# One program for attention and two expert stages, in place of three blocks with barriers between them

## The chip, the cores and the metric

The kernel runs on one core of one Trainium2 chip. The metric is device time in microseconds (us), the median of three runs; lower is better.

## The reference, cut to what matters

```python
# attention: batch 4, heads 8, sequence 768, head size 64, 4 sinks, window 128
scores = scale * np.matmul(q, k.transpose(0, 1, 3, 2))
scores = np.where(is_sink | in_window, scores, -1e9)
x = softmax(scores) @ v                     # -> 3072 rows of 512
# then twice, with 8 experts each, D = 512, F = 1024 (the second with a bias by modality)
logits = x @ w_gate                         # + modality_bias[modality_id] in the second
expert_idx = np.argmax(logits, axis=1)
for e in range(E):
    mask = expert_idx == e
    h = np.maximum(x[mask] @ w1[e], 0.0)
    out[mask] = gate_w[mask, None] * (h @ w2[e])
```

## The kernel before

Attention produces 24 tiles of 128 rows, and GpSimd scatters each row by an indirect DMA into the part of a DRAM buffer that belongs to its expert. Each expert stage walks over such tiles of 128 rows of one expert; TensorE multiplies in three fp32r passes (high by high, high by low, low by high). Each expert's rows are padded with 128 rows of zeros, and VectorE computes a small table (which tile belongs to which expert, where its rows begin) in two parts: part 1 behind the last tile of the stage in front, part 2 at the start of the stage. Attention, stage 1 and stage 2 are three blocks, and all engines meet at a barrier where a block ends. SyncE issues the first 3 paddings at the end of the part in front, GpSimd the other 5 at the start of the stage. SyncE loads the rows of tile 0 when expert 0's padding has landed, and those of tile 1 when the table and all paddings are there; TensorE runs 20 small matmuls ahead of the first transpose.

Of the kernel before, what the change touches and what calls it, by code (L numbers as in the profile page):

```python
# [26 lines left out]
P = 128  # L27
# [46 lines left out]
    0, 1, 2, 8, 40, 72, 104, 136, 168)  # L74
NTAB = 184
WARMUP = 16
PART1_LEVELS = 7
SP_PADS = 3
POOL_PIECE = 6
KNOWN = 5  # L80

# [35 lines left out]
def attention(nc, block, sb, ps, sem, cst, dram, stream, carry):  # L117
# [181 lines left out]
    def _(pe):  # L299
# [87 lines left out]
        def gate(g, b):  # L387
            pe.wait_ge(oT_ready, b * NBLK + (g + 1))
            if has(b, 4 * g + 7):
                pe.wait_ge(sink_ready, b * NBLK + (g + 2))  # L390
            for k in range(PAIRS):
                mm = pe.matmul(logits_wide, oT[:, k, :], gate_wide[:, k, :],
                               start=(k == 0), stop=(k == PAIRS - 1), skip_group_check=True)
            mm.then_inc(logits_ready, 1)
# [23 lines left out]
        def step(s, b):  # L418
            if has(b, s):
                scores(s, b)  # L420
            if s % 4 == 1 and has(b, s - 10):
                rank((s - 10) // 4, b)
            if has(b, s - 2):
                turn(s - 2, b)
            if s % 2 == 1 and has(b, s - 4):
                weigh(s - 5, b)
            if s % 4 == 0 and has(b, s - 5):
                turn_rows((s - 5) // 4, b)
            if s % 4 == 2 and has(b, s - 7):
                gate((s - 7) // 4, b)  # L430

        walk(pe, step)

# [93 lines left out]
    def _(dve):  # L527
# [146 lines left out]
        split_q(0, 0)  # L674
        dve.wait_ge(dram["const_loaded"][0], 16)
        walk(dve, step)
        dve.wait_ge(rank_ready, TILES + 1)
        for half in range(2):
            last = nc.vector.tensor_copy(carry[0:1, half * E:(half + 1) * E], ranks_ps[0:1, :])
        last.then_inc(place_own, 1)  # L680
        dve.wait_ge(place_own, 2)
        note_ends(nc, dve, dram, carry, 1, pos_ready, TILES)
        tables(nc, dve, dram, cst, carry, 1, dram["work"], 1)


    pool_steps = sem("pool_steps")

    @block.gpsimd
    def _(pool):
        nc.gpsimd.memset(dram["zeros"], 0.0).then_inc(dram["zeros_ready"], 1)  # L690
        nc.gpsimd.memset(vsink_raw, 0.0).then_inc(vsink_zero, 1)

        pay = cst("pay").rearrange("p (g w) -> p g w", w=PAY)

        def scatter(g, b):
            pool.wait_ge(x_ready, b * NBLK + (g + 1))
            if isinstance(b, int) and b == 0 and g == 0:
                pool.wait_ge(dve_own, 5)
            tile = b * NBLK + g
            pool.sem_inc(pool_steps, 1)  # L700
            for cols in (slice(0, 1), slice(2, PAY)):
                last = nc.gpsimd.tensor_copy(xrow[:, g % 3, D + cols.start:D + cols.stop],
                                             pay[:, bass.ds(tile, 1), cols].rearrange("p a w -> p (a w)"))
            last.then_inc(pay_ready, 1)
            pool.wait_ge(pay_ready, b * NBLK + (g + 1))
            pool.wait_ge(pos_ready, b * NBLK + (g + 1))
            pool.sem_inc(pool_steps, 1)
            pool.indirect_dma_start(
                out=dram["bucket1"], out_offset=bass.IndirectOffsetOnAxis(ap=position[:, g % 3:g % 3 + 1], axis=0),
                in_=xrow[:, g % 3, :], in_offset=None).then_inc(scattered[g % 3], 16)  # L710

        def gather_sinks(g, b):

            pool.wait_ge(probs_ready, b * STEPS + 4 * g + 4)
            if has(b, 4 * g - 1):
                pool.wait_ge(sink_turned, b * NBLK + g)
            pool.sem_inc(pool_steps, 1)
            nc.gpsimd.tensor_copy(psink[:, :, :, :], probs[:, g % 2, :, P:SIDE].unsqueeze(1)
                                  .broadcast_to([P, 3, H, NSINK])).then_inc(sink_gathered, 1)

        def place_sinks(b):

            if isinstance(b, int):
                pool.wait_ge(vsink_split, 1)
            else:
                pool.wait_ge(out_ready, b * NBLK)
            pool.sem_inc(pool_steps, 1)
            nc.gpsimd.tensor_copy(vsink_now[:, :], vsink[:, bass.ds(b, 1), :].rearrange("p a n -> p (a n)"))\
              .then_inc(vsink_placed, 1)

        def split_k(j, b):
            keys, keys_hi, keys_lo = keys_of(j)
            pool.wait_ge(k_rounded, b * QSTEPS + (j // 2 + 1))
            pool.sem_inc(pool_steps, 1)
            nc.gpsimd.tensor_tensor(keys_lo, keys, keys_hi.bitcast(F32), ALU.subtract).then_inc(k_split, 1)

        def step(s, b):
            if s % 4 == 3 and has(b, s):
                gather_sinks((s - 3) // 4, b)
            if s % 2 == 1 and has(b, s + 3):  # L740
                split_k(s + 3, b)
            if s == 4 and has(b, s):
                place_sinks(b)
            if s % 4 == 2 and has(b, s - 11):
                scatter((s - 11) // 4, b)

        for j in range(0, PAIRS, 2):
            split_k(j, 0)
        walk(pool, step)
        for side in scattered:  # L750
            pool.wait_ge(side, 16 * TILES // 3)


def choose_expert(nc, dve, own, logits, small, score, onehot, descend, gmax_ready, onehot_ready):
# [99 lines left out]
    return eng.value_load(tab[0:1, bass.ds(at, 1)], min_val=0, max_val=high)  # L854


def note_ends(nc, dve, dram, carry, stage, placed, rows):

    dve.wait_ge(dram["first_known"][stage - 1], 1)
    first = dve.value_load(dram["first"][stage - 1], min_val=0, max_val=E - 1)  # L860
    dve.wait_ge(placed, rows)
    nc.vector.tensor_copy(dram["ends"][stage - 1], carry[0:1, bass.ds(first, E)]).then_inc(dram["ends_known"][stage - 1], 1)

# [12 lines left out]
def experts(nc, block, stage, sem, cst, dram, stream, carry_in, carry_out, bufs):  # L876
# [33 lines left out]
    def first_rows(eng):  # L910

        eng.wait_ge(dram["first_known"][stage - 1], 1)
        eng.wait_ge(padded_first, 16)
        return eng.value_load(dram["first"][stage - 1], min_val=0, max_val=E - 1) * BUCKET

    def first_index(eng):

# [55 lines left out]
    def _(pe):  # L973
# [3 lines left out]
            mm.then_inc(x_turned, 1)  # L977


        for i in range(WARMUP // 2 + 2):  # L980
            pe.matmul(h_ps[:, 0, 0:P], ident, ident, start=True, stop=True, skip_group_check=True)
        pe.wait_ge(x_loaded, 16)
        turn_x()

# [151 lines left out]
    def _(dve):  # L1136
# [6 lines left out]
                                    xhi[:, :, :].rearrange("p c n -> p (c n)").bitcast(F32), ALU.subtract)\  # L1143
              .then_inc(x_lo, 1)

        tables(nc, dve, dram, cst, carry_in, stage, dram["work"], 2)
        keep_xlo(0)
        dve.wait_ge(table_ready, 1)

        def iteration(t, h, y, g):  # L1150
# [55 lines left out]
        chosen, dve_chosen = bufs["chosen"], named("dve_chosen")  # L1206
        n = run(dve, iteration)
        if gating:
            note_ends(nc, dve, dram, carry_out, 2, pos_ready, n)
            tables(nc, dve, dram, cst, carry_out, 2, dram["work"], 1)  # L1210


    pool_steps = named("pool_steps")
# [2 lines left out]
    def _(pool):  # L1216
        width = ROW if gating else D
        last_row = pool.to_reg(E * BUCKET - 1 if gating else N - 1)
        first_base = first_rows(pool)
        pad_buckets(pool, dram, stage, range(SP_PADS, E), "padded_pool")  # L1220

        def load_pay(t):
            start = isinstance(t, int) and t == 0
# [42 lines left out]
                load_pay(t)  # L1266

        n = run(pool, iteration)
        pool.wait_ge(scattered, n * 16)


def tables(nc, dve, dram, cst, carry, stage, work, part):

# [8 lines left out]
    def level(last):  # L1284

        levels[0] += 1
        last.then_inc(own, 1)
        dve.wait_ge(own, levels[0])
# [24 lines left out]
    V = nc.vector  # L1313
    ntot, nused = w["cum"][:, E - 1:E], w["cumused"][:, E - 1:E]
    if part == 1:
        dve.wait_ge(dram["first_known"][stage - 1], 1)
        first = dve.value_load(dram["first"][stage - 1], min_val=0, max_val=E - 1)
        level(V.tensor_tensor(w["cnt"], carry[0:1, bass.ds(first, E)], row("bucket0")[:, bass.ds(first, E)],
                              ALU.subtract))

# [54 lines left out]

    level(V.tensor_scalar(w["ta"], w["ta"], 1.0, float(KNOWN), ALU.add, ALU.max))
    level(V.tensor_tensor(w["tb"], w["tb"], w["ta"], ALU.max))
    V.tensor_scalar(tabf[0:1, T_NEXT:T_NEXT + TMAX], row("tline"), w["ta"], None, ALU.is_equal)
    V.tensor_scalar(w["new"], row("tline"), w["tb"], None, ALU.is_equal)

# [14 lines left out]
def program(nc, ins, out):  # L1395
# [3 lines left out]
    with ExitStack() as ctx:  # L1399
# [5 lines left out]
        def map_from(start):  # L1405
# [30 lines left out]
            ends_known=[sem(f"ends_known{m}") for m in range(2)],  # L1436
            padded_first=[sem(f"padded_first{m}") for m in range(2)],
            padded_sp=[sem(f"padded_sp{m}") for m in range(2)],
            padded_pool=[sem(f"padded_pool{m}") for m in range(2)])
        staging = sb("staging", [P, ST, 1024], F32)  # L1440
        slots = sb("slots", [P, 2, 2, ST * 1024], F32R)
        slot1 = lasting[0] - 2 * ST * 1024 * 4
# [15 lines left out]
            at, w = CONST[name]  # L1458
            return consts[:, at:at + w]

        with ExitStack() as inner:
            def ps_a(name, shape, dt):
                return inner.enter_context(nc.psum_tensor(name, shape, dt))

            with nc.Block() as block:
                attention(nc, block, sb_attention, ps_a, sem, cst, dram, stream, carry1[:, :])
        assert over[0] <= nc.sbuf_usable_end, over

        def ps(name, shape, dt):
            return ctx.enter_context(nc.psum_tensor(name, shape, dt))  # L1470

        bufs["psum"] = (ps("h_ps", [P, 2, 512], F32), ps("hT_ps", [P, 2, 512], F32), ps("x_ps", [P, D], F32),
                        ps("y_ps", [P, D], F32), ps("yT_ps", [P, D], F32), ps("g_ps", [P, 512], F32))
        for stage in (1, 2):
            with nc.Block() as block:
                experts(nc, block, stage, sem, cst, dram, stream, (carry1 if stage == 1 else carry2)[:, :],
                        carry2[:, :], bufs)

# [47 lines left out]
```

## Time and profile before

| | |
|---|---|
| median of 3 runs (lowest, highest) | 1041.56 us (1040.56, 1042.9) |
| the profiled execution: time, span | 1037.5 us, 1035.9 us |
| TensorE busy, share of the span | 960.2 us, 93% |
| VectorE, ScalarE, GpSimd busy | 485.5, 483.8, 233.7 us |
| last scatter of attention, issued at (GpSimd, L708) | 251.80 us, for 0.96 us |
| load of tile rows (xin<-bucket), issue to landing, median | 2.7 us |
| scatter (bucket<-xrow; bucket<-leaving), issue to landing, median | 2.8 us; 2.9 us |
| paddings (bucket<-zeros) by SyncE; by GpSimd, issue to landing, median | 2.9 us; 2.3 us |

Times within the execution count from the start of its span. In a row of the timeline, the bracket says how long the engine had been idle before and what released it. Stage 1 begins at 257.5 us and stage 2 at 677.7 us.

### The profile page before, as it was taken

The page shows a single profiled execution, that of the slowest core. Times are in us where ns is not written, and L with a number is a line of the kernel's source. Part 1 is how long each engine was busy: PE and PEld are TensorE (multiplying, and loading weights), DVE is VectorE, ACT ScalarE, POOL GpSimd, SP SyncE. Part 2 cuts the span into 40 slices and gives each one's busy share as a digit, 9 for nine tenths or more (in the row PEclk, how much of TensorE's full clock was granted, in tenths as well). Part 3 has the DMA queues.
Part 4 walks back from the last instruction along what each step waited for, and adds up shares of the span by engine and source line. Part 5 has one row for each costly group of instructions (what it writes and reads, how often), then busy time and mean ns, then how long its engine had stood idle before and what let it go on. Part 6 is the DMA issues. An engine that isn't in the chain of part 4 may idle for free. (4 is left out here: it accounts for less than half of the span.)

```text
span 1035.9 us, 23988 instructions
## 1 busy us (share of the span) xinstructions
PE 960.2 (93%) x5870; PEld 775.9 (75%) x5871; DVE 485.5 (47%) x1714; ACT 483.8 (47%) x1164; POOL 233.7 (23%) x355
## 2 busy tenths in 40 slices
PE   5999999993899999999999999569999999999995
PEld 3777777772688788888888888458888888888884
DVE  4778778777356334562536632725111151111132
ACT  5878888883345234363535533415222252222251
POOL 2234334431112111111221311311111111121221
PEclk7999999997999999999999999889999999999998
DMA  5233332352663311542335510148111142111110
GB/s 179 77 123 117 124 116 100 123 195 94 228 223 123 110 42 46 180 160 77 113 126 197 192 35 32 46 141 317 42 42 50 41 163 79 41 41 41 41 42 1
DMA packets 45124, 110.36 MB, mean 107 GB/s; under 512 B 5932, under 2 KB 6812, under 8 KB 45088
## 3 DMA queue, kind: packets, MB, share of 16 engines
q1 hardware_dynamic: 36064, 86.91, 24.6%
q0 software_dynamic: 8880, 22.43, 5.9%
q10 hardware_dynamic: 144, 0.60, 0.2%
q8 instruction: 15, 0.25, 0.1%
q14 instruction: 21, 0.17, 0.1%
HBM read 86.32 MB, written 25.46 MB: 108 GB/s over the span
## 5 line engine op out<-in xcount | busy, mean ns | idle before, releaser
L990 PE MATMUL h_ps<-slots,xhi 128*128 (+1 forms) x440 | 180.8, 411 | 5.2 <-DVE xlo L1142 4.8
L990 PE MATMUL y_ps<-slots,hThi 128*128 x440 | 180.9, 411 | 3.9 <-DVE hTlo L1198 3.9
L992 PE MATMUL y_ps<-slots,hTlo 128*128 x440 | 174.0, 395 | 0.0
L991 PE MATMUL y_ps<-slots,hThi 128*128 x440 | 173.8, 395 | 0.0
L991 PE MATMUL h_ps<-slots,xhi 128*128 (+1 forms) x440 | 173.6, 395 | 0.0
L992 PE MATMUL h_ps<-slots,xlo 128*128 (+1 forms) x440 | 173.4, 394 | 0.0
L1198 DVE TENSOR_TENSOR hTlo<-hT_ps,hThi 128x512 fp32r<-128x512 f32 x110 | 70.9, 686 | 181.1 <-ACT hThi L1121 181.0
L1090 ACT ACTIVATE hid<-h_ps 128x512 f32<-128x512 f32 x110 | 65.9, 599 | 191.7 <-PE h_ps L992 191.7
L1142 DVE TENSOR_TENSOR xlo<-x_ps,xhi 128x512 fp32r<-128x512 f32 x57 | 39.4, 691 | 240.2 <-ACT xhi L1096 240.0
L1116 ACT ACTIVATE yrow<-y_ps,paybuf 128x512 f32<-128x512 f32 x55 | 37.9, 688 | 216.7 <-PE y_ps L992 216.7
L848 DVE TENSOR_TENSOR slots<-staging,slots 128x1024 f32 (+1 forms) x96 | 113.8, 1243 | 6.3 <-ACT slots L842 3.9
L458 ACT ACTIVATE probs<-scores,nmax 128x260 f32<-128x260 f32 (+1 forms) x192 | 86.9, 460 | 43.6 <-DVE nmax L568 43.4
L990 PEld LDWEIGHTS h_ps<-slots,xhi 128*128 128x128 f32 x440 | 82.7, 188 | 22.4 <-issue 4.8
L990 PEld LDWEIGHTS y_ps<-slots,hThi 128*128 128x128 f32 x440 | 82.9, 188 | 20.5 <-issue 4.4
L992 PEld LDWEIGHTS h_ps<-slots,xlo 128*128 128x128 f32 x440 | 82.6, 188 | 19.7
L992 PEld LDWEIGHTS y_ps<-slots,hTlo 128*128 128x128 f32 x440 | 82.6, 188 | 19.6
L991 PEld LDWEIGHTS y_ps<-slots,hThi 128*128 128x128 f32 x440 | 82.9, 188 | 16.2
L991 PEld LDWEIGHTS h_ps<-slots,xhi 128*128 128x128 f32 x440 | 82.9, 188 | 16.0
L842 ACT CAST slots<-staging 128x1024 f32 (+1 forms) x96 | 94.6, 1058 | 0.5 <-DMA staging<-in_w 0.5
L1230 POOL DMA_INDIRECT bucket<-leaving,position x28 | 33.0, 1179 | 231.7 <-DVE yrow L1190 153.5
L568 DVE CUSTOM_DVE_ANT_0 scores<-scores,consts 128x260 f32<-128x260 f32 (+1 forms) x192 | 75.7, 427 | 18.6 <-PE scores L314 14.0
L1241 POOL COPY index<-position 128x1 int32<-128x1 int32 x26 | 4.9, 187 | 253.1 <-ACT yrow L1116 213.5
(186 smaller groups left out, 1495.4 us busy)
## 6 DMA issues: line engine op xcount, KB each, us to landing
staging<-in_w SPq DMA_DIRECT2D x48, 1024.0 KB, 5.7
xin<-bucket SPq DMA_DIRECT2D x57, 256.0 KB, 2.7
raw<-in_qk SPq DMA_DIRECT2D x24, 520.0 KB, 3.5
values<-in_v SPq DMA_DIRECT2D x24, 256.0 KB, 3.7
bucket<-zeros POOLq DMA_DIRECT2D x10, 264.0 KB, 2.3
bucket<-zeros SPq DMA_DIRECT2D x6, 264.0 KB, 2.9
paybuf<-bucket POOLq DMA_DIRECT2D x55, 8.0 KB, 2.1
consts<-in_consts ACTq DMA_DIRECT2D x1, 584.0 KB, 5.7
```

What stands on the lines that cost most here:

```text
L458: e = nc.scalar.activation(probs[:, g % 2, h, lo:], s_ps[s % 2][:, hh, lo:KEYS], ACT.Exp, bias=nmax[:, s % 2, hh:hh + 1], scale=-1.0, accu ...
L568: last = nc.vector.tensor_tensor_reduce(scored, scored, masks[:, i if i < 2 else 2 + i % 2, lo:], -SCALE, LARGE, ALU.add, ALU.min, nmax[:, ...
L842: nc.scalar.copy(self.piece(slot, 0, k), self.staging[:, k, :]).then_inc(self.hi[k // 4], 1)
L848: tensor_tensor(self.piece(slot, 1, k), self.staging[:, k, :], self.piece(slot, 0, k).bitcast(F32), ALU.subtract).then_inc(self.lo[0 if k ...
L990: pe.matmul(out, lhs_hi[:, c, :], hi, start=(start and k == 0), stop=False, skip_group_check=True)
L991: pe.matmul(out, lhs_hi[:, c, :], lo, start=False, stop=False, skip_group_check=True)
L992: mm = pe.matmul(out, lhs_lo[:, c, :], hi, start=False, stop=(stop and k == len(chunks) - 1), skip_group_check=True)
L1090: nc.scalar.activation(hid[:, half * 512:(half + 1) * 512], h_ps[:, half, :], ACT.Relu)\
L1116: nc.scalar.activation(yrow[:, 0:D], y_ps[:, :], ACT.Copy, scale=paybuf[:, 1:2]).then_inc(y_kept, 1)
L1142: nc.vector.tensor_tensor(xlo[:, :, :].rearrange("p c n -> p (c n)"), x_ps[:, :], xhi[:, :, :].rearrange("p c n -> p (c n)").bitcast(F32), ...
L1198: nc.vector.tensor_tensor(hTlo[:, half * 4:half * 4 + 4, :].rearrange("p c n -> p (c n)"), hT_ps[:, half, :], hThi[:, half * 4:half * 4 + ...
L1230: pool.indirect_dma_start(out=target, out_offset=where, in_=rows[:, 0:width], in_offset=None, bounds_check=last_row, oob_is_err=False).the ...
```

## The change

The three blocks become one, so that no engine waits at a barrier between the parts. What kept the order before is now a semaphore, `rows_sent`: GpSimd raises it when the last scatter has landed, and both loads of tile 0 wait for it. GpSimd issues 2 of its 5 paddings before it waits for the scatters, and 3 after. TensorE's 20 matmuls of 128x128 (fp32) ahead of the stage become 32 of 128x512 (bf16), and 16 such matmuls are added near the end of attention. VectorE loads the register with the first expert earlier, and it writes `xlo` of tile 0 between the levels of the table's part 2 instead of behind it.

```diff
+FILL = 32
+FILL_TAIL = 16
+POOL_EARLY = 2
@@ attention, TensorE's step
+            if isinstance(b, int) and b == B and s == 6:
+                for i in range(FILL_TAIL):
+                    pe.matmul(o_ps[:, :], ones, dram["zeros"].bitcast(BF16)[:, 0:D], start=True, stop=True,
+                              skip_group_check=True)
@@ attention, VectorE
         walk(dve, step)
+        first = first_expert(dve, dram, 1)
         dve.wait_ge(rank_ready, TILES + 1)
...
-        note_ends(nc, dve, dram, carry, 1, pos_ready, TILES)
-        tables(nc, dve, dram, cst, carry, 1, dram["work"], 1)
+        note_ends(nc, dve, dram, carry, 1, first, pos_ready, TILES)
+        tables(nc, dve, dram, cst, carry, 1, dram["work"], 1, first=first)
@@ attention, GpSimd
         walk(pool, step)
+        pad_buckets(pool, dram, 1, range(SP_PADS, SP_PADS + POOL_EARLY), "padded_pool")
         for side in scattered:
             pool.wait_ge(side, 16 * TILES // 3)
+        pool.sem_inc(dram["rows_sent"][0], 1)
+        pad_buckets(pool, dram, 1, range(SP_PADS + POOL_EARLY, E), "padded_pool")
@@ experts
     def first_rows(eng):
         eng.wait_ge(dram["first_known"][stage - 1], 1)
+        base = eng.value_load(dram["first"][stage - 1], min_val=0, max_val=E - 1) * BUCKET
         eng.wait_ge(padded_first, 16)
-        return eng.value_load(dram["first"][stage - 1], min_val=0, max_val=E - 1) * BUCKET
+        eng.wait_ge(dram["rows_sent"][stage - 1], 1)
+        return base
@@ experts, TensorE
-        for i in range(WARMUP // 2 + 2):
-            pe.matmul(h_ps[:, 0, 0:P], ident, ident, start=True, stop=True, skip_group_check=True)
+        for i in range(FILL):
+            pe.matmul(h_ps[:, 0, :], dram["ones_sb"], dram["zeros"].bitcast(BF16)[:, 0:D], start=True, stop=True,
+                      skip_group_check=True)
@@ experts, VectorE
-        tables(nc, dve, dram, cst, carry_in, stage, dram["work"], 2)
-        keep_xlo(0)
+        tables(nc, dve, dram, cst, carry_in, stage, dram["work"], 2, between=lambda: keep_xlo(0))
@@ experts, GpSimd
         first_base = first_rows(pool)
-        pad_buckets(pool, dram, stage, range(SP_PADS, E), "padded_pool")
...
         n = run(pool, iteration)
+        if gating:
+            pad_buckets(pool, dram, 2, range(SP_PADS, SP_PADS + POOL_EARLY), "padded_pool")
         pool.wait_ge(scattered, n * 16)
+        if gating:
+            pool.sem_inc(dram["rows_sent"][1], 1)
+            pad_buckets(pool, dram, 2, range(SP_PADS + POOL_EARLY, E), "padded_pool")
@@ program
-            with nc.Block() as block:
-                attention(nc, block, sb_attention, ps_a, sem, cst, dram, stream, carry1[:, :])
...
-        for stage in (1, 2):
-            with nc.Block() as block:
+        with nc.Block() as block:
...
+                attention(nc, block, sb_attention, ps_a, sem, cst, dram, stream, carry1[:, :])
...
+            for stage in (1, 2):
                 experts(nc, block, stage, sem, cst, dram, stream, (carry1 if stage == 1 else carry2)[:, :],
                         carry2[:, :], bufs)
```

## Rows read from the trace of the kernel before

**Rows 1.** Timeline, TensorE between attention and stage 1: start, us, engine, line, operation.

```profile
257.49 4.14 PE L981 MATMUL h_ps<-consts 128*128 128x128 f32 x20 [6.22 <-PEq L1465]
...
263.47 0.50 PE L990 MATMUL h_ps<-slots,xhi 128*128 128x512 f32 x1 [1.40 <-DVE xlo L1142]
...
270.87 0.65 PE L976 MATMUL x_ps<-consts,xin 128*128 128x128 f32 x4 [1.54 <-DMA xin<-bucket]
```

**Rows 2.** Timeline between stage 1 and stage 2: last scatter, TensorE's first works.

```profile
669.01 1.01 POOL L1230 DMA_INDIRECT bucket<-leaving,position  x1 [2.13 <-DVE position L786]
...
677.76 3.94 PE L981 MATMUL h_ps<-consts 128*128 128x128 f32 x20 [10.59 <-PEq L1475]
...
683.78 0.49 PE L990 MATMUL h_ps<-slots,xhi 128*128 x1 [1.66 <-DVE xlo L1142]
...
691.40 0.66 PE L976 MATMUL x_ps<-consts,xin 128*128 128x128 f32 x4 [1.77 <-DMA xin<-bucket]
```

**Rows 3.** Windows: span, busy us (x instructions) by engine, TensorE clock, DMA.

```profile
670.00:680.00 10.00, 2.24 (x10) 2.27 (x11) 5.05 (x28) 0.00 (x0) 0.32 (x2) 0.50 0.31 109
```

More of the change, by code:

```diff
@@ L854, in entry, with first_expert, note_ends @@
     return eng.value_load(tab[0:1, bass.ds(at, 1)], min_val=0, max_val=high)
-def note_ends(nc, dve, dram, carry, stage, placed, rows):
+def first_expert(dve, dram, stage):
     dve.wait_ge(dram["first_known"][stage - 1], 1)
-    first = dve.value_load(dram["first"][stage - 1], min_val=0, max_val=E - 1)
+    return dve.value_load(dram["first"][stage - 1], min_val=0, max_val=E - 1)
+def note_ends(nc, dve, dram, carry, stage, first, placed, rows):
     dve.wait_ge(placed, rows)
@@ L1208, in _ @@
         if gating:
-            note_ends(nc, dve, dram, carry_out, 2, pos_ready, n)
-            tables(nc, dve, dram, cst, carry_out, 2, dram["work"], 1)
+            first = first_expert(dve, dram, 2)
+            note_ends(nc, dve, dram, carry_out, 2, first, pos_ready, n)
+            tables(nc, dve, dram, cst, carry_out, 2, dram["work"], 1, first=first)
     pool_steps = named("pool_steps")
@@ L1268, in _, with tables @@
         n = run(pool, iteration)
+        if gating:
+            pad_buckets(pool, dram, 2, range(SP_PADS, SP_PADS + POOL_EARLY), "padded_pool")
         pool.wait_ge(scattered, n * 16)
-def tables(nc, dve, dram, cst, carry, stage, work, part):
+        if gating:
+            pool.sem_inc(dram["rows_sent"][1], 1)
+            pad_buckets(pool, dram, 2, range(SP_PADS + POOL_EARLY, E), "padded_pool")
+def tables(nc, dve, dram, cst, carry, stage, work, part, first=None, between=None):
     own, ready = dram["table_own"][stage - 1], dram["table_ready"][stage - 1]
@@ L1315, in tables @@
     if part == 1:
-        dve.wait_ge(dram["first_known"][stage - 1], 1)
-        first = dve.value_load(dram["first"][stage - 1], min_val=0, max_val=E - 1)
         level(V.tensor_tensor(w["cnt"], carry[0:1, bass.ds(first, E)], row("bucket0")[:, bass.ds(first, E)],
@@ L1377, in tables @@
     level(V.tensor_tensor(w["tb"], w["tb"], w["ta"], ALU.max))
+    between()
     V.tensor_scalar(tabf[0:1, T_NEXT:T_NEXT + TMAX], row("tline"), w["ta"], None, ALU.is_equal)
@@ L1438, in program @@
             padded_sp=[sem(f"padded_sp{m}") for m in range(2)],
-            padded_pool=[sem(f"padded_pool{m}") for m in range(2)])
+            padded_pool=[sem(f"padded_pool{m}") for m in range(2)],
+            rows_sent=[sem(f"rows_sent{m}") for m in range(2)])
         staging = sb("staging", [P, ST, 1024], F32)
@@ L1459, in cst, with ps_a @@
             return consts[:, at:at + w]
-        with ExitStack() as inner:
-            def ps_a(name, shape, dt):
-                return inner.enter_context(nc.psum_tensor(name, shape, dt))
-            with nc.Block() as block:
-                attention(nc, block, sb_attention, ps_a, sem, cst, dram, stream, carry1[:, :])
-        assert over[0] <= nc.sbuf_usable_end, over
         def ps(name, shape, dt):
             return ctx.enter_context(nc.psum_tensor(name, shape, dt))
-        bufs["psum"] = (ps("h_ps", [P, 2, 512], F32), ps("hT_ps", [P, 2, 512], F32), ps("x_ps", [P, D], F32),
-                        ps("y_ps", [P, D], F32), ps("yT_ps", [P, D], F32), ps("g_ps", [P, 512], F32))
-        for stage in (1, 2):
-            with nc.Block() as block:
+        with nc.Block() as block:
+            with ExitStack() as inner:
+                def ps_a(name, shape, dt):
+                    return inner.enter_context(nc.psum_tensor(name, shape, dt))
+                attention(nc, block, sb_attention, ps_a, sem, cst, dram, stream, carry1[:, :])
+            assert over[0] <= nc.sbuf_usable_end, over
+            bufs["psum"] = (ps("h_ps", [P, 2, 512], F32), ps("hT_ps", [P, 2, 512], F32), ps("x_ps", [P, D], F32),
+                            ps("y_ps", [P, D], F32), ps("yT_ps", [P, D], F32), ps("g_ps", [P, 512], F32))
+            for stage in (1, 2):
                 experts(nc, block, stage, sem, cst, dram, stream, (carry1 if stage == 1 else carry2)[:, :],
```

## The prediction

> TensorE bounds this kernel: the products of both expert stages run back to back, so only time in which TensorE stands still at a stage's start can be won. There are two such places.
>
> Attention to stage 1 [rows 1]: TensorE idles 6.22 us until the barrier opens at 257.49, the first product starts at 263.47, and tile 1's transpose waits until 270.87, 1.54 us late, because its rows are loaded only after GpSimd has issued five paddings. After the change SyncE can load as soon as the last scatter has landed: issued by 252.76, plus about 2.9, gives 255.7; issue and landing of the load take about 3.1 more. Transpose at 258.9, product near 261: about 2.5 us won. Three late paddings instead of five clear tile 1's stall: 1.5 more. Together 4.
>
> Stage 1 to stage 2 [rows 2]: the idle time is 10.59 us. The scatter was issued by 670.02, so its rows land near 673 and the first input near 676. VectorE, without the barrier, has its table far enough by then. Product near 678.3 instead of 683.78: 5.5 won. Tile 1's stall of 1.8 goes too. Together 7.3.
>
> The fill is the new risk. Products of 128x512 start 0.23 us apart at full clock; I estimate the same for the fill's, so 32 take 7.4 us at full and 14.7 at half clock. The clock was at 0.50 in the gap [rows 3], while TensorE idled. With the fill starting at once I expect about 3 us at half clock, then full: done in some 9 us, about when the inputs land. The sum is -11.3; I give back 1.5 for whatever else, beside the scatter, holds the barrier until 677.7.
>
> The strongest way to a slower kernel: the clock stays at half through both fills, TensorE transposes at 266 and 682, the first stage loses about 3 us net, the second wins only the stall, and the first products still run at half clock: about 1044 us.
>
> I predict 1031.8 us, with 1027.5 to 1037.5 as the range, and chances of 0.88 for faster, 0.06 for the same and 0.06 for slower.

## The result

| | before | with the change |
|---|---|---|
| time, median (lowest, highest) | 1040.72 us (1038.88, 1042.9) | 1033.73 us (1031.53, 1034.22) |
| profiled execution: time, span | 1037.5, 1035.9 us | 1031.53, 1030.0 us |

The ratio of the times is 0.9928, with a 95% interval of 0.991 to 0.9946: the change wins 7.0 us by the medians. Five runs stand behind each side; the median of 1041.56 us for the kernel before, with which the forecast reckoned, was that of three of them. Both profiled executions are faster than their kernel's median, by 3.2 us before and by 2.2 us with the change, and they lie 6.0 us apart.

The page of the changed kernel: the span, TensorE's row, TensorE in 40 slices and the clock granted to it, the chain that ended last.

```profile
span 1030.0 us, 24041 instructions
...
PE 975.0 (95%) x5907; PEld 778.3 (76%) x5911; DVE 486.3 (47%) x1714; ACT 483.3 (47%) x1164; POOL 227.6 (22%) x355
...
PE   5999999997899999999999999789999999999995
...
PEclk7999999999999999999999999899999999999999
...
PE 75%; DVE 8%; issue 6%; ACT 6%; DMA 1%; DVEq 1%; SPq 1%; ACTq 0%; POOL 0%; POOLq 0%
```

TensorE's busy time grew by 15 us. These are the added matmuls whose results nobody uses (the fill), so a busier TensorE is no sign of more useful work here. The chain can now be followed through the whole program; before, it could be followed back only to GpSimd at 677.5 us, where the barrier opened.

The timeline between attention and stage 1, with the change, the counterpart of [rows 1]: start, us, engine, line, operation.

```profile
250.95 8.67 PE L998 MATMUL h_ps<-zeros,ones_sb 128*128 128x512 bf16 x31
...
251.63 0.96 POOL L716 DMA_INDIRECT bucket<-xrow,position  x1 [2.70 <-DVE position L648]
...
252.87 2.85 SPq L887 DMA_DIRECT2D bucket<-zeros  x3
...
256.85 13.21 SPq L952 DMA_DIRECT2D xin<-bucket  x3
...
259.93 0.66 PE L993 MATMUL x_ps<-consts,xin 128*128 128x128 f32 x4 [0.30 <-DMA xin<-bucket]
...
262.05 0.50 PE L1008 MATMUL h_ps<-slots,xhi 128*128 128x512 f32 x1 [1.47 <-DVE xlo L1160]
...
268.33 0.66 PE L993 MATMUL x_ps<-consts,xin 128*128 128x128 f32 x4 [0.41 <-DMA xin<-bucket]
```

And between stage 1 and stage 2, the counterpart of [rows 2].

```profile
667.25 8.54 PE L998 MATMUL h_ps<-zeros,ones_sb 128*128 128x512 bf16 x31 [0.24 <-issue]
...
668.86 1.01 POOL L1247 DMA_INDIRECT bucket<-leaving,position  x1 [2.53 <-DVE ends L877]
...
669.61 2.83 SPq L887 DMA_DIRECT2D bucket<-zeros  x3
...
673.73 9.17 SPq L952 DMA_DIRECT2D xin<-bucket  x2
...
676.97 0.66 PE L993 MATMUL x_ps<-consts,xin 128*128 128x128 f32 x4 [1.17 <-DMA xin<-bucket]
...
679.35 0.49 PE L1008 MATMUL h_ps<-slots,xhi 128*128 x1 [1.73 <-DVE xlo L1160]
...
687.66 0.50 PE L1008 MATMUL h_ps<-slots,xhi 128*128 x1 [0.89 <-DVE xlo L1160]
```

The idle stretches of 6.22 and 10.59 us are gone, and the fill ends 0.30 and 1.17 us before the first input lands. One row of the clock, the counterpart of [rows 3] (windows: span, busy us by engine, clock, DMA):

```profile
670.00:680.00 10.00, 7.11 (x33) 3.31 (x31) 7.42 (x47) 0.58 (x1) 3.32 (x6) 0.97 0.74 265
```

The clock is at 0.97 where it was at 0.50.

To compare executions, the span is cut at four marks: TensorE's first rank product behind attention's last tile (the one that waits for `position`), tile 1's first product in stage 1, TensorE's last rank step in stage 1, tile 1's first product in stage 2. Each entry is the difference of two start times in the trace, in us; the experiments' rows are used below.

| kernel | attention | attention to tile 1 | stage 1 | stage 1 to tile 1 of stage 2 | rest | span |
|---|---|---|---|---|---|---|
| before | 251.1 | 22.3 | 393.7 | 26.9 | 342.1 | 1035.9 |
| with the change | 250.9 | 19.9 | 396.0 | 20.9 | 342.3 | 1030.0 |
| without the fill | 253.9 | 22.2 | 393.4 | 23.5 | 342.4 | 1035.4 |
| three blocks, no fill | 252.0 | 24.7 | 396.1 | 25.3 | 342.0 | 1040.1 |
| three blocks, fill in front | 252.0 | 26.2 | 392.6 | 29.2 | 342.0 | 1041.9 |
| gap filled too | 253.0 | 19.7 | 393.4 | 23.0 | 342.3 | 1031.4 |
| all five paddings late | 252.3 | 21.0 | 393.5 | 21.0 | 342.3 | 1029.9 |

The change won 2.4 us in the first place and 6.0 us in the second; stage 1 itself became 2.3 us longer in this execution.

### The profile page after: what moved, and what is told of

It is laid out like the page before. It is cut to its first block, busy times and chain, and to the rows that moved or that the text cites. A ratio compares the mean times of both kernels' runs of the same rounds, so it can differ in the third digit from the quotient of the medians.

```text
span 1030.0 us, 24041 instructions
## 1 busy us (share of the span) xinstructions
PE 975.0 (95%) x5907; PEld 778.3 (76%) x5911; DVE 486.3 (47%) x1714; ACT 483.3 (47%) x1164; POOL 227.6 (22%) x355
## 4 chain that ended last, share of the span: by engine, by line
PE 75%; DVE 8%; issue 6%; ACT 6%; DMA 1%; DVEq 1%; SPq 1%; ACTq 0%; POOL 0%; POOLq 0%
PE y_ps L1008 10%; PE y_ps L1010 9%; PE y_ps L1009 9%; PE h_ps L1008 9%; PE h_ps L1009 9%; PE h_ps L1010 9%; PE hT_ps L1075 4%; PE scores L317 2%; ACT probs L465 2%; PE x_ps L993 2%; PE attn_out L368 2%; PE attn_misc L395 2%; DVE scores L575 2%; PE turned L344 2%; PE g_ps L1055 2%
## 5 line engine op out<-in xcount | busy, mean ns | idle before, releaser
L1010 PEld LDWEIGHTS y_ps<-slots,hTlo 128*128 128x128 f32 x440 | 83.0, 189 | 19.7
L1010 PEld LDWEIGHTS h_ps<-slots,xlo 128*128 128x128 f32 x440 | 82.7, 188 | 19.7
L344 PE MATMUL turned<-consts,probs 128*128 128x128 f32 x352 | 60.1, 290 | 0.8 <-ACT probsT L254 0.8
```

Of the source, the lines that this page charges most:

```text
L344: mm = pe.transpose(bank[:, at:at + P], probs[:, g % 2, 2 * k + hh, c * SIDE:c * SIDE + P], ident)
L1010: mm = pe.matmul(out, lhs_lo[:, c, :], hi, start=False, stop=(stop and k == len(chunks) - 1), skip_group_check=True)
```

## What held the barrier

This was read from the trace of the kernel before. The view of the line of the last two blocks' ends (L1475) and of attention's block's end (L1465) lists the instructions of the barrier: durations in ns (least, median, most), first and last start in us.

```profile
L1475 POOLq DRAIN  x2: 4877/4958/5039, 672.4 to 1030.8; - x2
L1475 SPq DRAIN  x2: 7/65/123, 672.6 to 1002.0; - x2
L1475 DVEq DRAIN  x2: 17/92/166, 673.3 to 1024.3; - x2
...
L1465 POOLq DRAIN  x1: 2127/2127/2127, 255.1 to 255.1; - x1
...
L1465 DVEq DRAIN  x1: 17/17/17, 257.1 to 257.1; - x1
```

Behind stage 1 GpSimd starts its DRAIN at 672.4 us, when its last scatter has landed, and stays in it for 5.04 us, to 677.5. All others are there by 673.3. So the barrier costs more than 4 us beyond the work, and only because of GpSimd. Behind attention GpSimd's DRAIN took 2.13 us and ended at 257.2 us, when VectorE had just finished its part of the table (257.1), so a shorter DRAIN alone would have won nothing there.

## Experiments

**Without the fill.** Everything of the change but the wide matmuls.

```diff
-            if isinstance(b, int) and b == B and s == 6:
-                for i in range(FILL_TAIL): ...
-        for i in range(FILL):
-            pe.matmul(h_ps[:, 0, :], dram["ones_sb"], dram["zeros"].bitcast(BF16)[:, 0:D], ...)
+        for i in range(WARMUP // 2 + 2):
+            pe.matmul(h_ps[:, 0, 0:P], ident, ident, start=True, stop=True, skip_group_check=True)
```

> The changed kernel, but TensorE runs the old 20 matmuls of 128x128 ahead of each stage instead of the 32 wide ones, and the 16 wide ones near the end of attention are gone. Theory A (the fill buys clock for the first products): the 20 matmuls are over some 4 us after TensorE's last work in front, TensorE idles for 4 to 5 us before the first input, the granted clock stands at 0.50 there, and the first products of each stage run at half clock for some 3.4 us or more, 1.7 to 3.4 us lost in each of the two places; time 1036 to 1039 us. Theory B (the fill buys nothing, all of the gain comes from the barriers and the paddings): about 1033.7 us, as with the change.

Measured: 1037.5 us, ratio to the kernel before 0.9963 (0.9948 to 0.9978), so half of the gain is gone. TensorE's timeline between the stages in this kernel:

```profile
669.59 4.11 PE L993 MATMUL h_ps<-consts 128*128 128x128 f32 x20
680.29 1.12 PE L988 MATMUL x_ps<-consts,xin 128*128 128x128 f32 x4 [6.60 <-DMA xin<-bucket]
683.13 0.79 PE L1002 MATMUL h_ps<-slots,xhi 128*128 x1 [1.72 <-DVE xlo L1154]
```

And windows over both places (span, busy us by engine, clock, DMA):

```profile
260.20:270.40 10.20, 6.18 (x16) 4.72 (x17) 4.04 (x33) 0.58 (x1) 2.17 (x4) 0.50 0.43 141
676.60:686.80 10.20, 4.79 (x13) 3.62 (x14) 4.20 (x35) 0.58 (x1) 2.17 (x4) 0.50 0.45 150
```

TensorE idles 6.60 us behind the small matmuls, the clock falls to 0.50 and is still there when the products begin: the first takes 0.79 us in place of 0.49. The two places are 2.3 and 2.6 us longer than with the fill. Theory A holds. The 16 wide matmuls near attention's end and the 32 ahead of each stage were taken out together, so what the 16 are worth alone is not shown.

**Three blocks, no fill.** As above, with the barriers back and GpSimd's three late paddings behind them.

```diff
-        with nc.Block() as block:
-            ...attention(...), then both experts(...)
+            with nc.Block() as block:
+                attention(...)
+        for stage in (1, 2):
+            with nc.Block() as block:
+                experts(...)
```

> As the kernel without the fill, and also with the three blocks and their barriers back and with GpSimd's 3 late paddings behind the barrier; the 2 early paddings, xlo inside the table and the early register load stay. Theory A (the barrier between the stages is held by GpSimd's DRAIN, 5.04 us long in the kernel before, from 672.4 us on): GpSimd again reaches its DRAIN when the last scatter has landed, at about 672.3, the DRAIN again lasts about 5 us, the barrier opens at about 677.5, and only tile 1's stalls (1.5 and 1.8 us) go: 1037.5 to 1039.5 us. Theory B (the paddings' order and xlo bring the gain, and the barrier costs no more than the signals it passes): within 1 us of the kernel without the fill, and a barrier that opens before 675 us.

Measured: 1041.09 us, ratio 0.9992 (0.9973 to 1.001), no faster than the kernel before. The barrier's instructions behind stage 1:

```profile
L1489 POOLq DRAIN  x2: 4713/4996/5278, 678.0 to 1035.1; - x2
L1489 DVEq DRAIN  x2: 17/92/166, 678.4 to 1028.6; - x2
L1489 SPq DRAIN  x2: 7/66/124, 678.5 to 1006.3; - x2
```

And TensorE's timeline behind it:

```profile
683.62 4.12 PE L992 MATMUL h_ps<-consts 128*128 128x128 f32 x20 [10.62 <-PEq L1489]
```

The transposes of tile 1 in the two stages:

```profile
274.27 0.66 PE L987 MATMUL x_ps<-consts,xin 128*128 128x128 f32 x4 [0.36 <-DMA xin<-bucket]
...
695.68 0.65 PE L987 MATMUL x_ps<-consts,xin 128*128 128x128 f32 x4
```

GpSimd's DRAIN takes 5.28 us, and the barrier opens 5 us after all others are there, TensorE's idle time being 10.62 us against 10.59 before. The DRAIN part of theory A holds; its time (1037.5 to 1039.5) was too low, since behind attention GpSimd's DRAIN started later, behind its two early paddings, and took 4.05 us (2.13 before), so that place is 2.4 us longer than in the kernel before. Against the kernel without the fill, the barriers cost 3.6 us in the medians, 2.4 and 1.8 us in the two places.

Tile 1's transpose waits 0.36 us in stage 1 and not at all in stage 2, where the kernel before had 1.54 and 1.77 us ([rows 1], [rows 2]). So three late paddings in place of five clear this stall even with the barrier in front of them. Its 1.8 us are in the second place, which is 25.3 us long against 26.9.

**The gap near stage 1's end filled too.**

```diff
                 if not h:
+                    if gating:
+                        for i in range(9):
+                            pe.matmul(h_ps[:, 0, :], dram["ones_sb"], dram["zeros"].bitcast(BF16)[:, 0:D],
+                                      start=True, stop=True, skip_group_check=True)
                     y_half(0)
```

> The changed kernel with 9 more wide matmuls in stage 1's last round, where TensorE idles 2.39 us before the last y product (650.6 to 653.0 us). Theory A (the 2.4 us won at stage 1's start are given back near its end, because the granted clock falls to 0.50 from 653.6 to 657.0 us behind this idle stretch and again from 663.8): with the gap filled the clock stays at 1.00 in 652 to 658, the last scatter of stage 1 is issued 1.5 to 2 us earlier than 668.86, and the time falls by 1.5 to 4 us against the change's 1033.7 (to 1030 to 1032). Theory B (the clock there falls whatever TensorE does in the gap, or the end of stage 1 is set by ScalarE's and VectorE's splitting): no change, 1033.7 us.

Measured: 1033.48 us, ratio 0.9919 (0.989 to 0.9949), no different from the change. Windows of the changed kernel, then of this one:

```profile
650.00:654.00 4.00, 1.61 (x8) 1.21 (x9) 4.00 (x6) 4.00 (x6) 0.44 (x1) 0.95 0.17 68
654.00:658.00 4.00, 4.00 (x17) 3.27 (x15) 4.00 (x4) 1.09 (x2) 0.97 (x2) 0.62 0.04 2
```

```profile
650.00:654.00 4.00, 3.61 (x23) 2.18 (x22) 4.00 (x6) 3.30 (x5) 1.11 (x1) 1.00 0.17 68
654.00:658.00 4.00, 4.00 (x22) 3.06 (x20) 4.00 (x5) 2.62 (x4) 1.41 (x2) 1.00 0.03 2
...
680.00:684.00 4.00, 4.00 (x12) 3.12 (x12) 0.05 (x1) 0.03 (x1) 0.00 (x0) 0.63 0.09 12
```

In this execution the clock stayed at 1.00 over the filled gap and stage 1 took 393.4 us in place of 396.0, as theory A had it. But the clock fell at stage 2's start instead, where it had not in the changed kernel's profile, and that place took 23.0 us in place of 20.9. The time did not fall, so what one short drop of the clock costs is shown, and that filling this gap saves it on average is not. With the gap open, four of the other profiled kernels took 392.6 to 393.7 us in stage 1 without such a drop, and the one with three blocks and no fill took 396.1 us with one, from 659.8 to 663.2 us. So the drop comes in some executions only, and this run does not show that the filled gap is what kept it away.

**All five paddings late.**

```diff
-POOL_EARLY = 2
+POOL_EARLY = 0
```

> The changed kernel, but GpSimd issues none of its 5 paddings before it waits for the scatters and all 5 after them. Theory A (the early paddings are worth nothing in one program: even with all five behind the scatters the last one lands near 265 us in the first place and near 681.5 in the second, before tile 1's rows are wanted, and GpSimd is free to signal the last scatter up to 0.8 us sooner in the first place): tile 1's transpose waits no more than the 0.41 us of the changed kernel plus at most 0.5, time within 1 us of 1033.7. Theory B (the paddings' order carries part of the gain, as the prediction's terms of 1.5 and 1.8 us had it): tile 1's transpose waits 1.5 us or more in each place, time 1036 to 1037.

Measured: 1031.46 us, ratio 0.9919 (0.9904 to 0.9934), which overlaps the change's interval (0.991 to 0.9946). The transposes that wait for rows, in this kernel:

```profile
261.11 0.66 PE L993 MATMUL x_ps<-consts,xin 128*128 128x128 f32 x4 [1.72 <-DMA xin<-bucket]
...
676.54 0.66 PE L993 MATMUL x_ps<-consts,xin 128*128 128x128 f32 x4 [1.03 <-DMA xin<-bucket]
...
685.22 0.66 PE L993 MATMUL x_ps<-consts,xin 128*128 128x128 f32 x4 [0.45 <-DMA xin<-bucket]
```

Tile 1's transpose waits 0.45 us in stage 2 and shows no wait in stage 1, where [rows 2] and [rows 1] had 1.77 and 1.54. The reading in stage 1 is blurred: the clock was at 0.50 from 264.2 to 267.6 us, so the stretch from the first product to this transpose took 7.2 us in place of 6.3 and hid what wait there may have been. The time settles it: the two early paddings carry none of the gain, as theory A has it. The median is 2.3 us under the change's 1033.73, more than theory A's 1 us, but the ratios to the kernel before, 0.9919 and 0.9928, differ by 0.9 us only; whether that is real stays open, since the intervals overlap.

**Three blocks, fill in front of the barrier.** The kernel of the second experiment, with 16 wide matmuls near attention's end and 32 in front of each barrier.

```diff
+            if isinstance(b, int) and b == B and s == 6:
+                for i in range(FILL_TAIL): ...
@@ end of attention, and of stage 1 (there into h_ps)
+        for i in range(FILL):
+            pe.matmul(o_ps[:, :], ones, dram["zeros"].bitcast(BF16)[:, 0:D], start=True, stop=True, ...)
```

> The three blocks with the barriers and the 20 small matmuls behind them (the kernel of the second experiment, 1041.1 us), plus the fill's wide matmuls in front of each barrier: 16 near the end of attention, 32 behind TensorE's last work of attention, 32 behind its last work of stage 1. Theory A (barrier and fill hang together: behind the barrier the 20 matmuls cover the load anyway and the first products already run at full clock, so a fill alone wins nothing, and merging alone loses part of its gain to half clock): time within 1.5 us of 1041.1, and the first product of stage 2 is as far behind TensorE's last work of stage 1 (17.1 us) as without the fill. Theory B (the fill's 3.8 us, seen between the changed kernel and the one without fill, come by itself): about 1037.3 us.

Measured: 1043.47 us, ratio 1.0027 (1.0012 to 1.0043), slower than the kernel before. TensorE's timeline:

```profile
670.81 8.75 PE L1093 MATMUL h_ps<-zeros,ones_sb 128*128 128x512 bf16 x32
683.20 2.47 PE L999 MATMUL h_ps<-consts 128*128 128x128 f32 x20 [3.64 <-PEq L1500]
686.65 0.66 PE L994 MATMUL x_ps<-consts,xin 128*128 128x128 f32 x4 [0.98 <-DMA xin<-bucket]
689.04 0.79 PE L1008 MATMUL h_ps<-slots,xhi 128*128 x1 [1.73 <-DVE xlo L1164]
```

Behind the fill TensorE idles again for 3.64 us until the barrier opens, and stage 2's first product comes 18.3 us behind the last rank step (17.1 without this fill). Theory B falls: this fill wins nothing while the barriers stand.

Theory A had neither this delay nor a time 2.4 us over the 1041.1 us. Most of the loss lies in the clock behind the barrier. The fill had brought it to 1.00, so the 20 small matmuls took 2.47 us in place of 4.12 and were over before the input landed. The clock then fell to 0.50, from 688.1 to 694.9 us in stage 2 and from 268.2 to 271.7 us in stage 1, and the first products ran slowly: 0.79 us for the first of stage 2. The two places are 1.5 and 3.9 us longer than without this fill; 1.2 us of the latter is the later first product, where the last scatter was issued 3.6 us behind the last rank step in place of 2.1. Behind attention the fill itself also held the barrier: TensorE's DRAIN ended at 262.1 us, GpSimd's at 260.7. A fill behind the barrier, in place of the small matmuls, was not run with three blocks.

## Why the prediction was right, with a gain forecast 2.8 us too large

The main cause: the change took away the barrier at which all engines waited for GpSimd, and filled what was left of TensorE's wait, so that the first products run at full clock. Between the stages GpSimd sat in the DRAIN of the block's end for 5.04 us, from 672.4 to 677.5 us, while all others were there by 673.3. In the profiled executions the start of tile 1's products moved from 26.9 to 20.9 us behind stage 1's last rank step, 6.0 us. The 2.4 us won between attention and stage 1 were lost again within stage 1 in this execution. The medians moved by 7.0 us, from 1040.7 to 1033.7. With the three blocks put back and no fill the kernel took 1041.1 us, with one block and no fill 1037.5, with one block and the fill 1033.7: each part is worth 3 to 4 us. With the blocks kept and the fill in front of the barriers the kernel took 1043.5 us, so this fill won nothing there.

The forecast added up 4.0 us behind attention and 7.3 us between the stages, gave back 1.5 us, and so came to a gain of 9.8 us and to 1031.8 us. Measured were a gain of 7.0 us and 1033.7 us. The mechanism was the one forecast; both places were forecast too large.

**Between attention and stage 1: 4 us forecast, 2.4 measured.** The forecast let SyncE issue the first load when the last scatter had landed, about 3 us behind the end of that scatter's issue, and took 3.1 us from the load's issue to the transpose. The second part was as forecast (3.1 us from the issue at 256.85 to the transpose at 259.93), but the issue came 4.3 us behind the end of the scatter's issue at 252.6. The signal `rows_sent` was not what it waited for: GpSimd raised it at 255.5 us, about when forecast. SyncE was issuing its own three paddings until 255.7 and read the expert's register behind them, until 256.6. So the first product came 1.25 us earlier, counted from attention's last rank product, not 2.5. The idle time won in front of tile 1's transpose was 1.1 us against 1.5 forecast.

**Between the stages: 7.3 us forecast, 6.0 measured.** The same term: `rows_sent` was up at 672.0 us, but SyncE read its register until 673.5 and issued the load 3.9 us behind the end of the scatter's issue (669.87 to 673.73), and it landed at 676.9, not at 676. Tile 1's stall went as forecast (1.8 us).

**The stall of tile 1.** The forecast said that three late paddings instead of five clear it. That is borne out: with the three blocks and their barriers kept, and three paddings late, tile 1's transpose waited 0.36 us in stage 1 and not at all in stage 2, against 1.54 and 1.77 us in the kernel before. It is not the only way: with one block and all five late, the transpose showed a wait of 0.45 us in stage 2 and none in stage 1 (where products at half clock may have hidden one), and the kernel took 1031.5 us, so without the barrier in front of the paddings their order hardly matters.

**The early `xlo`.** The change also moved `xlo` of tile 0 from behind the table's part 2 into its middle; the forecast gave this no price of its own. Tile 1's transpose still waits 0.4 us in stage 1, and its load hangs on that table. VectorE now waits for the input of `xlo` in the middle of the table's part 2, idle for 1.62 us, and ends the table at 263.1 us; only then can SyncE read where tile 1's rows begin. The steps of the table behind `xlo` take 1.2 us, so the trace suggests that they would have fitted into the wait in front of it. No run took `xlo` back alone, so what its new place is worth is not shown.

**The fill.** Forecast: some 9 us, about 3 us of it at half clock, done about when the inputs land. It took 8.7 and 8.5 us, the clock was at 0.50 for the first 3.3 and 3.4 us (to 254.2 and 670.7 us), and TensorE then waited 0.3 and 1.2 us. That was right, and it mattered: without it the first products of both stages ran at a granted clock of 0.50 (the 1.2 GHz level), 0.79 us for the first of stage 2 in place of 0.49, and each place was 2.3 to 2.6 us longer. The forecast priced the fill only as a risk and did not price what its absence would cost.

**The 1.5 us given back.** The forecast allowed it in case something beside the scatter held the barrier and stayed. Something did hold it, GpSimd's DRAIN, but it left with the barrier. So the term stood for a cost that did not come. That the forecast time lies within 1.9 us of the measured one is in part luck: it owes 1.5 us to this term, and 0.8 us to a start from 1041.6 us where five runs gave 1040.7. In the profiled execution 2.3 us were given back elsewhere: stage 1 took 396.0 us in place of 393.7, and TensorE's clock fell to 0.50 from 653.6 to 657.0 us, behind an idle stretch of 2.39 us that the kernel before has too, without the fall, and again from 663.8 us. With nine matmuls put into that stretch the clock stayed up there and stage 1 took 393.4 us, but the clock fell at stage 2's start in that execution and the kernel took 1033.5 us all the same. So such short falls come and go between executions. The median lies 2.2 us above the profiled execution; where the other runs lost that is not shown. One candidate is the start of attention: the clock's first half-speed stretch ended at 25.5 us in the profiles before and after the change, and at 34.9 and 34.5 us in the profiles without the fill and with the gap filled, whose attention took 2 to 3 us longer.

The Trainium skill, in "TensorE: Matmul & The Clock Gate", Part 1 on the clock gate, says that the stretch at half clock varies from run to run of one kernel, because the monitor that sets the clock is not tied to the kernel's start. The traces here agree as far as different kernels can show it: attention is the same work in all but its last microseconds, and its first half-clock stretch ended at 24.9 to 34.9 us.

**The way to a slower kernel** needed a clock that stays at half through both fills. In the changed kernel it rose 3.3 and 3.4 us after their start. It can take longer: with the fill in front of the barriers, the clock stayed at 0.50 for the first 5.9 us of the fill behind attention.

## What to carry to other kernels

Where blocks end in the profile, look at the DRAIN of each engine at the barrier before you look at the work: the engine that drains longest (here GpSimd, behind its scatters, 5.04 us) sets when all others go on, and a semaphore in place of the barrier asks only for what is really needed. When a wait on TensorE's path can't be removed, cover all of it up to the landing of the input; a few matmuls at its start, with idle time behind them, left the first real products at half clock here. Cover it only where nothing else holds TensorE afterwards: a fill in front of a barrier made this kernel slower. When a gain of 2 us matters, compare executions stretch by stretch, since one short fall of the clock can cost as much. And in a change of many parts, a step moved forward can itself be made to wait: look at what now waits behind it.

## What the runs showed of the hardware that was not expected

- GpSimd's DRAIN at the block's end behind attention took 2.13 us in the kernel before and 4.05 us with three blocks and no fill; behind stage 1 it took 5.04 and 5.28 us. With the fill in front of the barriers it took 4.03 and 5.41 us. At the very end of the changed kernel it took 5.05 us. SyncE's and VectorE's took 0.17 us or less, ScalarE's 0.42 to 0.70. What GpSimd's waits for is not shown: it starts when the scatters have landed, and behind attention it was longer (4.05 against 2.13) where two paddings had just been issued by GpSimd.
- TensorE's own DRAIN took 0.26 us behind a few rank products and 4.05 us right behind the 32 wide matmuls, where it began at 675.5 us and ended with the last of them, at 679.6.
- The idle stretch of 2.39 us near stage 1's end was followed by a fall of the clock to 0.50 in two of the six profiled executions that have it; stage 1 took 396.0 and 396.1 us there, and 392.6 to 393.7 in the other four.
